# Attention in pairs of steps, and the order of routing's units

### What is the reference?

```python
scores = where(keep, q @ k.T / sqrt(64), -1e9)       # 2 x 8 heads, 768 x 768
keep = (key < 4) | ((0 <= query - key) & (query - key < 128))
a = exp(scores - max(scores)); x = (a / (sum(a) + 1e-9)) @ v     # 1536 rows of 512
h = x @ w_in                                          # 512 x 2048
P = a[0] + a[1]*h + a[2]*h**2 + a[3]*h**3
Q = 1 + abs(b[0])*abs(h) + abs(b[1])*h**2
x2 = (P / (Q + 1e-6)) @ w_out                         # 2048 x 512
# then top-1 routing: each row goes to the expert (of 8) with the largest logit of x2 @ w_gate,
# at most 384 rows an expert: out = gate * (relu(x2 @ w1[e]) @ w2[e])
```

### What does the change do?

Steps from 16 on go in 20 pairs (units), each in one iteration (row) of the loop: both turns behind `hidden`, both scores of the next pair and both values behind `down`. The turned probabilities of a pair go into the two score banks and are copied by one ScalarE instruction; sum, reciprocal, normalisation and the splits of a pair are one instruction each. Routing's units lie behind `down` on TensorE, and behind the numerator on VectorE and ScalarE, in iterations that have no row. The diff, cut:

```diff
+LONE = FIRST + 2
+ROWS = [1, 3, 6, 8, 11, 13, *range(FB - 1, 2 * FB - 1, 2), *range(2 * FB - 1, 3 * FB, 3)]
+TURN_OF = {at: FIRST + n for n, at in enumerate(ROWS)}
+SCORE_OF = {at: FIRST + n + 1 for n, at in enumerate(ROWS[:-1])}
+UNITS = FIRST + (NS - FIRST) // 2
+TAIL_OF = {18: (0, 0), 20: (0, 1), 22: (0, 2), 24: (0, 4), 26: (0, 6), 30: (0, 9), 32: (0, 11),
+           35: (1, 0), 36: (1, 1), 38: (1, 2), 39: (1, 3), 41: (1, 4), 44: (1, 6), 47: (1, 9), 48: (1, 11)}
...
     def turn_bank(s):
-        return y_bank[0] if early(s) and s % 2 else turned
+        if s < LONE:
+            return y_bank[0] if s % 2 else turned
+        return sc_even[:, s % 2, :]
...
+        def score_pair(u):
+            first, second = steps_of(u)
+            pe.wait_ge(max_ready, first)
+            if u > FIRST + 1:
+                pe.wait_ge(pt_ready, rows_to(first - 2))
+            scores(first)
+            scores(second)
...
 (TensorE)
         for i in range(NI):
-            if i in SCORE_OF:
-                if tail_slot(i - 1):
-                    tail_taken(*tail_slot(i - 1))
-                scores(SCORE_OF[i])
-            if i in TURN_OF and i != 1:
-                turn(TURN_OF[i])
             hidden(i)
-            if i in TURN_OF and i != 2:
-                values(TURN_OF[i])
+            elif i in TURN_OF:
...
+                for s in steps_of(TURN_OF[i]):
+                    turn(s)
             if i in STAR_X_AT:
                 star_turn(STAR_X_AT[i])
-            if tail_slot(i):
-                if i in SCORE_OF:
-                    scores_taken(pe, SCORE_OF[i])
-                tail(*tail_slot(i))
             if i >= LAG:
                 down(i - LAG)
+            if i in TAIL_OF:
+                pe.wait_ge(max_ready, scored(i) + 1)
+                tail(*TAIL_OF[i])
+            if i in LATE_OF:
+                tail(*LATE_OF[i])
+            if i in SCORE_OF and i > 1:
+                score_pair(SCORE_OF[i])
+            if i in TURN_OF:
+                for s in steps_of(TURN_OF[i]):
+                    values(s)
...
 (ScalarE)
+        def pair_out(u):
+            s = steps_of(u)[0]
+            act.wait_ge(pt_psum, rows_to(s))
+            act.wait_ge(o_ready, u)
+            n = len(chunks_of(s))
+            w = QT if n == 1 else P
+            nc.scalar.copy(prob_t[0:w, :, 0:2 * n].rearrange("p m j q -> p m (j q)"),
+                           sc_even[0:w, :, 0:2 * n * QT]).then_inc(pt_ready, 1)
...
 (VectorE)
+        def normalize_pair(u):
+            s = steps_of(u)[0]
+            m = s % PROBS
+            dve.wait_ge(inv_ready, rows_to(s))
+            n = keys(s)
+            p = prob[0:QT, m:m + 2].rearrange("p m h k -> p (m h) k")[:, :, 0:n]
+            tt(p, p, flat(row_inv, u).unsqueeze(2).broadcast_to([QT, 4, n]), ALU.mult).then_inc(p_ready, 1)
```

More of the change, by code:

```diff
@@ L46 @@
 SPLIT_FIRST = 14
-SPLIT_ORDER = [*range(SPLIT_FIRST), *range(FB, FB + 6), FB - 2, *range(FB + 6, FB + 10), FB - 1, *range(FB + 10, W_CHUNKS)]
+SPLIT_ORDER = [*range(SPLIT_FIRST), *range(FB, FB + 5), FB - 2, *range(FB + 5, FB + 9), FB - 1, *range(FB + 9, W_CHUNKS)]
 SPLIT_LATE = {5: FB - 2, 9: FB - 1}
@@ L65 @@
 WARM = (4, 1)
[L67 to L74, removed]
+LONE = FIRST + 2
[3 more added lines that the diff above has]
+UNITS = FIRST + (NS - FIRST) // 2
 TAIL_AT = FB + LAG
 TAIL_END = 13
-STAR_AT = (GROUPS - 1) * FB + TAIL_AT + TAIL_END
+TAIL_OF = {18: (0, 0), 20: (0, 1), 22: (0, 2), 24: (0, 4), 26: (0, 6), 30: (0, 9), 32: (0, 11),
+           35: (1, 0), 36: (1, 1), 38: (1, 2), 39: (1, 3), 41: (1, 4), 44: (1, 6), 47: (1, 9), 48: (1, 11)}
+TAIL_OF.update({2 * FB + TAIL_AT + n: (2, n) for n in range(TAIL_END)})
+LATE_OF = {22: (0, 3)}
+NEXT_OF = {25: (0, [4]), 27: (0, [5, 7]), 29: (0, [8]), 30: (0, [9]), 31: (0, [10]),
+           41: (1, [4]), 42: (1, [5]), 44: (1, [7]), 45: (1, [8]), 46: (1, [12]), 47: (1, [9, 10])}
+NEXT_OF.update({2 * FB + TAIL_AT + n: (2, [n]) for n in range(TAIL_END)})
+OUT_AT = {TAIL_AT + g * FB: g for g in range(ALL - 1)}
+STAR_AT = 3 * FB - 1
+STAR_ROWS_AT = 3 * FB + 1
 SW = 2 * KD
@@ L95, in early, with unit_of, steps_of, units_to @@
     return s < FIRST
-def tail_slot(i):
-    g, n = divmod(i - TAIL_AT, FB)
-    return (g, n) if 0 <= g < ALL - 1 and n < TAIL_END else None
+def unit_of(s):
+    return s if s < FIRST else FIRST + (s - FIRST) // 2
+def steps_of(u):
+    return [u] if u < FIRST else [2 * u - FIRST, 2 * u - FIRST + 1]
+def units_to(s):
+    return unit_of(s) + 1
+def rows_to(s):
+    return s + 1 if s < LONE else unit_of(s) + 2
+def scored(i):
+    return steps_of(FIRST + sum(at < i for at in SCORE_OF))[-1]
+def after_row(i):
+    return i - 1 in TURN_OF
 def program(nc, ah, wh, ab, w_gate, w1, w2, out):
@@ L260, in program, with score_of @@
     y_bank = [nc.alloc_psum_tensor(f"y{j}", [P, 512], fp32) for j in range(GTILES)]
-    def score_bank(s):
-        return sc_odd if early(s) and s % 2 else sc_even
+    def score_of(s, h, n):
+        bank = sc_odd if early(s) and s % 2 else sc_even
+        at = 0 if early(s) else s % 2 * KP
+        return bank[0:QT, h, at:at + n]
     def turn_bank(s):
-        return y_bank[0] if early(s) and s % 2 else turned
+        if s < LONE:
+            return y_bank[0] if s % 2 else turned
+        return sc_even[:, s % 2, :]
     def out_bank(s):
@@ L325, in star_bank, with x_rows @@
         return (sc_odd[:, 0, :], turned[:], y_bank[2][:])[j]
-    def x_bank(s):
-        return out_bank(s)[:, 2 * P:2 * P + QT] if early(s) else out_bank(s)[:, 0:QT]
-    def x_cols(s):
+    def x_rows(u):
+        s = steps_of(u)[0]
         b, t, r = tile_of(s)
-        return slice(NEW[t], QT), slice(Q0[t] + NEW[t], Q0[t] + QT)
+        new = slice(NEW[t], QT)
+        cols = slice(Q0[t] + NEW[t], Q0[t] + QT)
+        if early(u):
+            return out_bank(s)[:, 2 * P:2 * P + QT].unsqueeze(1), slice(r, r + 1), new, cols
+        return turned[:, 0:2 * QT].rearrange("p (r q) -> p r q", r=2), slice(r, r + 2), new, cols
     def sem(name):
@@ L484, in values, with next_inputs @@
             if s >= V_SLOTS:
-                sp.wait_ge(o_ready, s - V_SLOTS + 1)
+                sp.wait_ge(o_ready, units_to(s - V_SLOTS))
             n = len(chunks_of(s)) * P
             sp.dma_start(vs[:, s % V_SLOTS, 0:n], ah[s][:, QK:QK + n]).then_inc(v_in[s % V_SLOTS], 16)
[L490 to L494, removed]
+        def next_inputs(u):
+            for s in steps_of(u):
+                if s + 2 < NS:
+                    values(s + 2)
+            for s in steps_of(u):
+                if s + QK_SLOTS < NS:
+                    queries_keys(s + QK_SLOTS)
         def weight_chunk(n):
@@ L535, in _ @@
         for s in range(FIRST - 1):
-            if s + 8 <= FIRST + QK_SLOTS:
+            if s + 8 < FIRST + QK_SLOTS:
                 queries_keys(s + 8)
@@ L541, in _ @@
         for i in range(NI):
+            if i == 0:
+                values(FIRST + 3)
+                queries_keys(FIRST + QK_SLOTS)
+                queries_keys(FIRST + QK_SLOTS + 1)
             if i in SCORE_OF:
@@ L555, in _ @@
             if i == STAR_AT:
-                sp.wait_ge(o_ready, NS)
+                sp.wait_ge(o_ready, UNITS)
                 sp.wait_ge(star_ready, 1)
@@ L562, in _ @@
                     star_weights(first, c)
-            if tail_slot(i) and tail_slot(i)[1] == 0:
-                store_group(tail_slot(i)[0])
+            if i in OUT_AT:
+                store_group(OUT_AT[i])
             if i in STAR_LOW_AT:
@@ L710, in _ @@
         for i in range(NI):
+            if i >= 2 and after_row(i):
+                g_low(i - 1)
             denominator(i)
-            if i >= 1:
+            if i == 1:
+                weight_low(FB)
+            if i >= 1 and not (i >= 2 and after_row(i)):
                 g_low(i - 1)
-            if i < FB:
-                weight_low(FB + i)
+            if 2 <= i <= FB:
+                weight_low(FB + i - 1)
             if i in SPLIT_LATE:
@@ L720, in _ @@
                 route_consts()
-            if i == STAR_AT:
+            if i == STAR_ROWS_AT:
                 pool.wait_ge(star_ready, 1)
@@ L799, in scores @@
             pe.wait_ge(qk_in[qk_slot(s)], qk_landed(s))
-            if s >= 2:
-                scores_taken(pe, s - 2 if s <= FIRST else s - 1)
-            dst = score_bank(s)
+            if 2 <= s <= FIRST:
+                pe.wait_ge(max_ready, s - 1)
             slot = qk_of(s)
@@ L822, in turn @@
             else:
-                pe.wait_ge(p_ready, s - FIRST + 1)
+                pe.wait_ge(p_ready, rows_to(s) - FIRST)
+            dst = turn_bank(s)
             j = 0
@@ L830, in turn @@
                     j += 1
-            last.then_inc(pt_psum, 1)
+            if s < LONE or s % 2:
+                last.then_inc(pt_psum, 1)
         def values(s):
-            pe.wait_ge(pt_ready, s + 1)
+            pe.wait_ge(pt_ready, rows_to(s))
```

(130 more changed lines are left out.)

36 lines of the change are left out of this document (13 added, 23 removed).

### What does the profiler show before the change?

One profiled execution on the slowest core, in us unless ns is written; L12 is line 12 of the kernel. 1 busy time (PEld: TensorE's weight loads), 2 busy tenths in 40 slices (PEclk: granted clock), 3 DMA queues, 4 the chain that ended last, 5 costly groups with the idle time before them and its releaser, 6 DMA issues.

```text
span 437.6 us, 8452 instructions
## 1 busy us (share of the span) xinstructions
PE 424.8 (97%) x2690; PEld 341.7 (78%) x2691; DVE 346.3 (79%) x996; ACT 286.2 (65%) x740; POOL 263.6 (60%) x297
## 2 busy tenths in 40 slices
PE   8998999999999999999999999999999999999994
PEld 5666878777887777777777787877888888879873
DVE  3777987997887979899878869999877789863454
ACT  6997776777766766767777766656586576663300
POOL 6996678787876534544554534554589766468301
PEclk9999899999999999999999999999999999999999
DMA  7994235932123111112212212000163100003001
GB/s 217 355 311 137 66 98 163 326 98 67 48 63 113 51 60 48 40 57 60 59 40 91 57 32 71 12 1 1 49 207 132 48 23 3 1 25 122 0 25 50
DMA packets 30077, 37.52 MB, mean 86 GB/s; under 512 B 3536, under 2 KB 21968, under 8 KB 30032
## 3 DMA queue, kind: packets, MB, share of 16 engines
q1 hardware_dynamic: 29552, 35.39, 25.3%
q0 software_dynamic: 480, 1.57, 1.1%
HBM read 29.87 MB, written 7.08 MB: 84 GB/s over the span
## 4 chain that ended last, share of the span: by engine, by line
PE 82%; DVE 8%; issue 3%; POOL 2%; ACT 2%; SPq 1%; DMA 1%; POOLq 0%; DVEq 0%
PE sc_odd L789 30%; PE y L789 29%; PE sc_even L789 11%; PE turned L789 6%; PE turned L828 5%; PE sc_even L895 1%; DMA qk_spare<-ah 1%; DVE h_num L1459 1%; DVE h_num L1457 1%; DVE prob L1413 1%; DVE h_num L1449 1%; PE y L828 1%; DVE sc_odd L1443 1%; DVE h_den L1440 1%; ACT h_num L1215 1%
## 5 line engine op out<-in xcount | busy, mean ns | idle before, releaser
L668 POOL TENSOR_SCALAR h_den<-h_inv,coef 128x384 f32<-128x384 f32 x64 | 48.5, 758 | 128.2 <-ACT h_inv L1208 127.8
L789 PE MATMUL sc_odd<-x_hi,w_hi 128*128 128x384 f32 x256 | 90.9, 355 | 0.3 <-issue 0.3
L789 PE MATMUL sc_odd<-x_hi,w_lo 128*128 128x384 f32 x256 | 86.6, 338 | 0.0
L789 PE MATMUL sc_odd<-x_lo,w_hi 128*128 128x384 f32 x256 | 86.4, 337 | 0.0
L789 PE MATMUL y<-w_hi,g_hi 128*128 128x512 f32 x192 | 80.0, 417 | 0.9 <-POOL g_lo L676 0.9
L789 PE MATMUL y<-w_lo,g_hi 128*128 128x512 f32 x192 | 75.4, 393 | 0.0
L789 PE MATMUL y<-w_hi,g_lo 128*128 128x512 f32 x192 | 75.3, 392 | 0.0
L671 POOL TENSOR_TENSOR h_den<-h_den,h_inv 128x384 f32<-128x384 f32 x64 | 68.4, 1068 | 5.3
L676 POOL TENSOR_TENSOR g_lo<-h_num,g_hi 128x384 fp32r<-128x384 f32 x64 | 65.7, 1026 | 4.2 <-ACT g_hi L1225 4.2
L1197 ACT ACTIVATE h_inv<-h_den,coef 128x384 f32<-128x384 f32 x64 | 39.5, 616 | 42.1 <-POOL h_den L671 41.7
L1147 ACT ACTIVATE prob<-prob,neg_max 112x244 f32<-112x244 f32 (+1 forms) x112 | 53.1, 478 | 15.0 <-DVE neg_max L1392 14.9
(11 more groups left out here) (242 smaller groups left out, 821.5 us busy)
## 6 DMA issues: line engine op xcount, KB each, us to landing
qk<-ah SPq DMA_DIRECT2D x40, 178.0 KB, 2.4
stage<-wh SPq DMA_DIRECT2D x26, 256.0 KB, 3.4
vs<-ah SPq DMA_DIRECT2D x48, 128.0 KB, 2.8
sw<-w SPq DMA_DIRECT2D x16, 256.0 KB, 2.7
result<-zeros SPq DMA_DIRECT2D x1, 3072.0 KB, 13.7
x_dram<-x2s SPq DMA_DIRECT2D x12, 256.0 KB, 2.3
spare<-wh SPq DMA_DIRECT2D x6, 256.0 KB, 4.5
qk_spare<-ah SPq DMA_DIRECT2D x8, 178.0 KB, 4.3
```

What stands on the lines that cost most here:

```text
L668: nc.gpsimd.tensor_scalar(h_den[:, s], u, coef[:, AB + 1:AB + 2], coef[:, AB:AB + 1], ALU.mult, ALU.add).then_inc(lin_ready, 1)
L789: return nc.tensor.matmul(dst, lhsT, rhs, start=start, stop=stop)
```

### How long did it take before?

| | |
|---|---|
| time, median of 3 runs (us) | 438.67 |
| profiled execution: its own time / its span (us) | 439.39 / 437.6 |
| TensorE (PE) busy, share of the span | 97% |
| weight loads (PEld) | 78% |
| VectorE (DVE) | 79% |
| ScalarE (ACT) | 65% |
| GpSimd (POOL) | 60% |
| mean granted TensorE clock | 0.994 |

### Faster or slower?

The kernel now needs 5.9% more time.

| | before | after |
|---|---|---|
| time, median (us) | 438.66 (438.50 to 446.59, 4 runs) | 464.74 (464.05 to 465.04, 4 runs) |
| ratio to before, 95% interval | | 1.0587 [1.0567, 1.0607] |
| profiled execution: its own time / its span (us) | 439.39 / 437.6 | 464.05 / 462.3 |
| TensorE busy (us) | 424.8 | 420.6 |
| ScalarE takes the magnitude of block 0, 16, 32, 48, 63 (us from the start) | 37.5, 126.3, 224.8, 317.6, 386.6 | 37.5, 138.6, 250.2, 339.6, 411.3 |

What follows compares the result with a forecast made beforehand. The prediction took TensorE, busy 97% of the span, as the loop's bound: 438.7 - 10 (start and drain saved over 20 pairs) + 2 (bursts on VectorE and ScalarE) = 430.7 us, range 425 to 437.

Steps and rivals of the forecast that it cites:

- TensorE is the bound, and what can be won is the start and drain of its small groups.: In the loop TensorE is busy 97% of the span; only its small attention groups' start and drain can be won, or nothing.
- A pair saves 0.64 us by its fills, 10 us in all.: TensorE's small groups: a pair's second step costs 1.2 instead of 1.84 us; 20 pairs give 13 us, counted as 10.
- The double copy on ScalarE mostly fits.: Next pair's scores wait for ScalarE's double-width copy: about 1 us, ending at 2.4, while turn and w_out take 3.0 us.
- 2 us for bursts on VectorE and ScalarE.: VectorE and ScalarE carry two steps in one iteration and none in the next; 2 us taken off the gain.
- The strongest counter-case named in the prediction: ScalarE's copy and VectorE's normalisation about 1 us late in 20 rows: TensorE loses 20, gains 10; 449 us; over 2% slower 0.09.
- Routing's units are worth nothing by themselves.: Routing's units move in the loop but are neither fewer nor shorter, so they count for nothing by themselves.

### Why was the prediction wrong?

**The main cause.** The change makes a row's softmax and the next block's magnitude wait for the quotient of the previous block. VectorE takes the row maxima behind that quotient, where before they stood ahead of it, and ScalarE takes the high part of g (g is the quotient's result, which goes to w_out in a high and a low part) ahead of the exponents and the magnitude. That closes a loop through three in-order engines: quotient, maxima, exponents, magnitude of the next block, denominator on GpSimd, reciprocal on ScalarE, refinement and quotient. With a pair in it, and the double normalisation beside it, a row and the iteration after it take 13.9 us where TensorE needs 11.3. The number that shows such an order as enough by itself: the kernel before, with single steps and nothing changed but the maxima's place, takes 495.3 us instead of 439.4. The number that shows the softmax work in this loop as nearly all of the loss: with its maxima, exponents and normalisation cut to 8 of 244 columns the changed kernel reaches block 63 at 383.8 us, where it took 411.3 and the kernel before 386.6; of the 25 us lost in the first 32 blocks 23 are back.

**"TensorE is the bound, and what can be won is the start and drain of its small groups."** True of the kernel before (97% busy, 82% of its chain). It was taken over to the kernel after without following the other engines' order through the diff. This is the step that failed. In the kernel before the exponents ran on ScalarE while VectorE refined the previous block; with nothing but the maxima moved behind the quotient TensorE's share there fell from 97 to 88%. A bound read from a profile holds for that order of the other engines.

**"A pair saves 0.64 us by its fills, 10 us in all."** The mechanism was right and the size a little low: where TensorE set the pace, a pair took 2.70 us in its small groups against 3.32 for two single steps, and the two w_out blocks came down from 2.26 to 2.10 us each, while the hidden block behind the pair rose from 2.12 to 2.30: 0.8 us a pair. The second step's three groups added 1.04 us where the prediction took 1.2, its estimate of 0.4 us for each. Busy time as a whole fell by only 4.2 us; the mean granted clock fell from 0.994 to 0.979, which over 420.6 us is about 6 us the other way, an estimate, and the rest was not traced. In blocks 32 to 47, where the rows stand three iterations apart, the changed kernel was 3.4 us faster; that the two buffers between the engines can take up a row there is an argument, not a measurement. Where rows stand two apart, the saving did not shorten the time.

**"The double copy on ScalarE mostly fits."** Right, and beside the point: no wait of TensorE in the loop is for this copy. The prediction looked at the one new wait that the diff spells out and not at the moved lines without a new wait.

**"2 us for bursts on VectorE and ScalarE."** This is the term that was mis-sized, and the burst isn't a matter of load (VectorE's share fell from 79% to 71%). Idle time of TensorE grew by 28.9 us. The strongest counter-case named in the prediction, copy and normalisation 1 us late in 20 rows and 449 us, had the right sign and part of the right operation: with the normalisation alone cut to 8 columns, the loop ended 15.7 us earlier. But it stretched the loop mostly in another way than by making the turn wait: it stands ahead of VectorE's numerator and it stretches GpSimd's product.

**"Routing's units are worth nothing by themselves."** Nearly: put back ahead of w_out and the numerators, within the same iterations, they gave 3.4 us of 26.

**What no single undo gives back.** With exponents and normalisation behind the numerators the kernel took 455.4 us, with the maxima ahead of the quotient 454.7, with the exponents behind the magnitude alone 468.1. Each takes work out of the loop at one place and meets the next limit: the turn waits for the late normalisation, or VectorE waits for scores that TensorE gives only at the row's end. And each left one tie in place that the prediction did not see either: in the iteration after a row ScalarE takes the high part of g ahead of the magnitude, and GpSimd the low part ahead of the denominator, and both need the quotient. With the exponents and the normalisation moved, and again with the maxima moved, the chain passes through it. So the order is enough to cause such a loss, but putting back the maxima gave 10.1 us of 26, and how much the high and low parts of g, the late scores and the double portion each hold was not separated. In the first 16 blocks, where TensorE's wait for the weights' split is its largest (9.6 us in all), this split stands behind the late denominator in the chain; with the softmax cut to 8 columns 10.6 of the 12.3 us lost there came back.

### What carries over to other kernels?

When TensorE is at its bound, write down for one iteration the loop through the other engines in their program order, and compare its length with TensorE's; do it again for the order after the change, above all for moved lines that bring no new wait. A move that puts an independent task behind a result of the previous block can put it into that loop: here 0.8 us of maxima and 1.1 us of exponents of single steps cost 56 us. Look in the same way at every engine that waits for the moved result: here VectorE's maxima and ScalarE's high part of g both tied the next block to the last quotient, and taking away one left the other. Doubling a portion and halving how often it comes was no loss where it came every third iteration (3.4 us gained) and a loss where it came every second (13.1 us).

### What did the runs show of the hardware?

GpSimd's product with a scalar, normally 0.67 us, took 1.68 us when VectorE's normalisation of 1.18 us had started 0.03 us before it, as if it had hardly moved until that ended; beside the normalisation of a single step (0.67 us) it took 1.16 us. The Trainium skill says in "SBUF — State Buffer", section "SBUF: two separate sides", that VectorE and GpSimd share a pair of ports under an exclusive lock, which a VectorE instruction with two SBUF inputs, against a GpSimd instruction that reads SBUF, takes for its whole length if it starts first. The durations here nearly agree: a full block would have ended the product at 224.81 us, an estimate from its 0.67 us and that rule, and it ended at 224.67. GpSimd's time went from 263.6 to 274.7 us with the same instructions, and the stretched product lay in the loop.

A wait of TensorE can cost twice, since its granted clock fell behind some of them. Two stretches of the kernel after (stretch, length, busy times of the five engines, then the granted clock):

```profile
53.00:56.00 3.00, 0.72 (x9) 0.54 (x7) 1.25 (x3) 1.32 (x3) 2.75 (x3) 0.64 0.01 3
56.00:60.20 4.20, 4.20 (x11) 2.87 (x11) 4.06 (x8) 3.08 (x6) 3.57 (x4) 0.50 0.18 62
```

TensorE is busy for 0.72 of 3 us and then gets a clock of 0.50, the lower of its two levels (1.2 GHz), for 4.2 us; its w_out block took 4.18 us there instead of 2.1. The Trainium skill, "TensorE: Matmul & The Clock Gate", section "Part 1: The HAM clock gate", says that an idle array is given 1.2 GHz and a busy one 2.4; the trace agrees. The mean clock went from 0.994 to 0.979.
